# Fused recurrent attention and gated layers: the transposes of a moved behind the state product, and a second buffer for raw r

### Which function is being tuned?

```
for t in range(S):                     # S = 768, B = 4, H = 8, D = 40
    y[:, :, t] = einsum('bhd,bhde->bhe', r_t, state)
    Sa    = einsum('bhde,bhe->bhd', state, a_t)
    state = state * w_t[:, :, None, :] - einsum('bhd,bhe->bhde', Sa, b_t) \
            + einsum('bhd,bhe->bhde', v_t, k_t)
x = y as (B, S, H*D); out = moe2(moe(x))   # the two gated layers
```

### What does the change do?

The four transposes of raw a leave their place ahead of the state product and come after the transposes of the state, in the steps where both a unit and a chunk are present (s = 8 to 23). Raw r gets a second buffer and a semaphore for each, so that r of unit v+2 is requested when unit v has been transposed. The ring of scaled a goes from 10 slots to 9.

```diff
--- before.py
+++ after.py
@@ -15,7 +15,7 @@
 def attention_memory(nc, stage):
 
     P, C, H, D, HP = 128, 32, 8, 40, 64
-    RE, RA, RN, RK, RR, RV = 12, 10, 9, 12, 2, 2
+    RE, RA, RN, RK, RR, RV = 12, 9, 9, 12, 2, 2
     RAW = H * 2 * HP
     t = Tensors()
     with ExitStack() as ctx:
@@ -35,10 +35,11 @@
         t.e_scan = sb("e_scan", [P, 16, C])
         t.r_scan = sb("r_scan", [P, 16, C])
         t.kb_t = sb("kb_t", [P, 2, 4, P])
-        t.raw_r = sb("raw_r", [P, H, HP])
+        raw_r0 = sb("raw_r0", [P, H, HP])
         t.t_pair = sb("t_pair", [P, 2, C, C])
         t.e_t = sb("e_t", [P, RE, 4, 2, 2, C])
         t.a_t = sb("a_t", [P, RA, 2, 2, 4, C])
+        t.raw_r = [raw_r0, sb("raw_r1", [P, H, HP])]
         t.prod = sb("prod", [P, C * C // 8])
         t.x_sb = sb("x_sb", [P, 2, H, D])
         t.kb_n = sb("kb_n", [P, RK, 2, 4, 2, D])
@@ -190,7 +191,7 @@
         k_in = [sem(f"k_in{n}") for n in range(2)]
         b_in = [sem(f"b_in{n}") for n in range(2)]
         first_in = {n: sem(f"first_in_{n}") for n in "wkba"}
-        r_in = sem("r_in")
+        r_in = [sem(f"r_in{n}") for n in range(2)]
         v_in = [sem(f"v_in{n}") for n in range(RV)]
         w_full, a_full, k_full, b_full, r_full = sem("w_full"), sem("a_full"), sem("k_full"), sem("b_full"), sem("r_full")
         kbn_full, g_full = sem("kbn_full"), sem("g_full")
@@ -310,7 +311,7 @@
 
             def load_r(v_):
                 for be in range(2):
-                    sp.dma_start(raw_r[be * HP:(be + 1) * HP, :, 0:D], rows_of(r, 2 * (v_ % 2) + be, v_ // 2)).then_inc(r_in, 16)
+                    sp.dma_start(raw_r[v_ % 2][be * HP:(be + 1) * HP, :, 0:D], rows_of(r, 2 * (v_ % 2) + be, v_ // 2)).then_inc(r_in[v_ % 2], 16)
 
             def load_v(c):
                 for bt in range(B):
@@ -359,9 +360,9 @@
 
             for s in range(NC + LAG + 2):
                 ur = unit(s - 1 - R_LAG)
-                if ur is not None and ur + 1 < NU:
+                if ur is not None and ur + 2 < NU:
                     sp.wait_ge(r_full, ur + 1)
-                    load_r(ur + 1)
+                    load_r(ur + 2)
                 cv = chunk(s - 1 - LAG)
                 if cv is not None and cv + RV < NC:
                     sp.wait_ge(vt_full, cv + 1)
@@ -389,6 +390,8 @@
                         next_a(pair)
                     if u == 3:
                         load_r(0)
+                    if u == 6:
+                        load_r(1)
                 for g in range(SETS):
                     if s != FIRST[g] + LAG - 1:
                         continue
@@ -456,7 +459,8 @@
             for n in "kba":
                 for buf in raw[n]:
                     pool.memset(buf[:, :, :, D:HP], 0.0).then_inc(padded, 1)
-            pool.memset(raw_r[:, :, D:HP], 0.0).then_inc(padded, 1)
+            for buf in raw_r:
+                pool.memset(buf[:, :, D:HP], 0.0).then_inc(padded, 1)
             pool.memset(ident[:], 0.0).then_inc(const_step, 1)
             pool.memset(mask[:], 1.0).then_inc(const_step, 1)
             pool.wait_ge(const_step, 2)
@@ -753,7 +757,7 @@
         @block.tensor
         def _(pe):
             pe.wait_ge(mask_step, 5)
-            pe.wait_ge(padded, 9)
+            pe.wait_ge(padded, 10)
 
             def transposes(bank, tiles):
                 for n, tile in enumerate(tiles):
@@ -813,8 +817,13 @@
                         pe.wait_ge(vt_out, c)
                     wait_raw(pe, "b", b_in, u)
                     transposes(p3[:, 1], four(raw["b"][pair % 2], u % 2)).then_inc(b_full, 1)
-                    wait_raw(pe, "a", a_in, u)
-                    transposes(p2[:, 0], four(raw["a"][pair % 2], u % 2)).then_inc(a_full, 1)
+
+                    def turn_a():
+                        wait_raw(pe, "a", a_in, u)
+                        transposes(p2[:, 0], four(raw["a"][u // 2 % 2], u % 2)).then_inc(a_full, 1)
+
+                    if c is None:
+                        turn_a()
                 if c is not None:
                     if c:
                         pe.wait_ge(z_done, c)
@@ -845,6 +854,8 @@
                         last = transposes(p1[:, be], [z[:, be, 2 * n:2 * n + 2].rearrange("p x d -> p (x d)") for n in range(4)])
                     last.then_inc(s_full, 1)
                 if c is not None:
+                    if u is not None:
+                        turn_a()
                     pe.wait_ge(x_out, 2 * c + 2)
                     pe.wait_ge(x_moved, 2 * c + 2)
                     pe.wait_ge(t_in, T_IN[set_of(units_of(c)[0])[0] + 1])
@@ -881,12 +892,12 @@
                     pe.transpose(cols_bank, gm.rows_raw[:], ident[0:FT + 3 * 2 * FT, 0:FT + 3 * 2 * FT]).then_inc(gm.cols_full, 1)
                 ur = unit(s - R_LAG)
                 if ur is not None:
-                    pe.wait_ge(r_in, 32 * (ur + 1))
+                    pe.wait_ge(r_in[ur % 2], 32 * (ur // 2 + 1))
                     if u is not None:
                         pe.wait_ge(n_done, 2 * u)
                     if c is not None:
                         pe.wait_ge(s_out, c + 1)
-                    transposes(p1[:, 1], [raw_r[:, 2 * h:2 * h + 2].rearrange("p x d -> p (x d)") for h in range(4)]).then_inc(r_full, 1)
+                    transposes(p1[:, 1], [raw_r[ur % 2][:, 2 * h:2 * h + 2].rearrange("p x d -> p (x d)") for h in range(4)]).then_inc(r_full, 1)
                 if u is not None:
                     pe.wait_ge(k_scaled, u + 1)
                     pe.wait_ge(b_scaled, u + 1)
```

### What does the profiler show before the change?

How to read it: one execution, slowest core, us unless ns; L and a number is a source line. 1 busy time by engine, 2 the same in 40 slices (tenths; PEclk the granted TensorE clock), 3 DMA queues, 4 the chain that set the end, 5 groups by cost and what they waited for, 6 DMA issues and landing times.

```text
span 843.0 us, 26664 instructions
## 1 busy us (share of the span) xinstructions
PE 778.6 (92%) x11685; PEld 723.1 (86%) x11685; DVE 533.6 (63%) x802; ACT 395.7 (47%) x545; POOL 298.4 (35%) x548
## 2 busy tenths in 40 slices
PE   5868998899998898898899999999999999999998
PEld 4757887788888786777788999999999999999998
DVE  5995775687787665433458479524795347853485
ACT  2223443445354345454555177711877127671285
POOL 5288883680780888850011200212003020030200
PEclk9897998999999999989999999999999999999999
DMA  8996655666756557347160010100101001100001
GB/s 112 146 134 95 121 103 111 119 107 125 123 95 128 94 118 142 63 90 162 36 200 1 1 39 19 47 1 1 38 20 48 1 1 38 48 19 1 1 1 47
DMA packets 242975, 58.89 MB, mean 70 GB/s; under 512 B 229392, under 2 KB 239020, under 8 KB 242860
## 3 DMA queue, kind: packets, MB, share of 16 engines
q1 hardware_dynamic: 195148, 48.34, 29.2%
q10 hardware_dynamic: 47712, 8.85, 6.5%
HBM read 43.01 MB, written 14.16 MB: 68 GB/s over the span
## 4 chain that ended last, share of the span: by engine, by line
PE 50%; POOL 27%; DMA 7%; SPq 6%; issue 5%; DVE 3%; ACT 2%; ACTq 0%; POOLq 0%; DVEq 0%
PE p L1128 42%; POOL t_pair L501 9%; POOL t_half L498 8%; POOL t_half L501 5%; POOL prod L498 5%; PE p L1220 3%; PE p L760 2%; SPq L412 2%; DMA t_pair<-m_scratch 1%; DMA stage<-in_moe_w_sg_dram 1%; SPq L318 1%; DMA t_pair<-m_more 1%; SPq L286 1%; SPq L377 1%; DMA t_scratch<-t_pair 1%
## 5 line engine op out<-in xcount | busy, mean ns | idle before, releaser
L1443 POOL TENSOR_TENSOR big<-stage,big 128x1024 fp32r<-128x1024 f32 x12 | 28.8, 2397 | 252.3 <-DVE stage L1383 252.3
L1128 PE MATMUL p<-xs,w 128*128 128x384 f32 x560 | 110.1, 335 | 0.0
L1128 PE MATMUL p<-wsg_hi,big 128*128 128x384 f32 x384 | 98.6, 335 | 2.0 <-ACT stage L1282 1.7
L1128 PEld LDWEIGHTS p<-xs,w 128*128 128x128 f32 x560 | 98.5, 188 | 0.3
L498 POOL TENSOR_TENSOR t_half<-t_pair 128x30 f32<-128x30 f32 (+14 forms) x120 | 65.7, 547 | 68.8 <-DMA t_pair<-m_more 38.1
L1128 PE MATMUL p<-wo,big 128*128 128x320 f32 x576 | 87.3, 309 | 0.0
L1128 PEld LDWEIGHTS p<-wo,big 128*128 128x128 f32 x576 | 85.3, 188 | 1.2 <-issue 1.2
L501 POOL TENSOR_TENSOR t_pair<-t_pair,t_half 128x30 f32<-128x30 f32 (+14 forms) x120 | 71.7, 597 | 9.4
L535 ACT ACTIVATE x_sb<-p 32x320 f32<-32x320 f32 x48 | 20.5, 428 | 114.5 <-PE p L827 87.1
L1128 PEld LDWEIGHTS p<-wsg_hi,big 128*128 128x128 f32 x384 | 69.6, 188 | 3.0 <-ACT stage L1282 2.4
L1292 ACT ACTIVATE big<-tmp 128x768 fp32r<-128x768 f32 x16 | 13.6, 848 | 95.5 <-DVE tmp L1403 95.5
(11 more groups left out here) (160 smaller groups left out, 1738.3 us busy)
## 6 DMA issues: line engine op xcount, KB each, us to landing
raw_r<-in_r_dram SPq DMA_DIRECT2D x48, 80.0 KB, 3.6
x_scratch<-y_t ACTq DMA_DIRECT2D x48, 80.0 KB
vp<-in_v_dram SPq DMA_DIRECT2D x88, 40.0 KB, 2.5
out_dram<-stage SPq DMA_DIRECT2D x11, 320.0 KB, 2.3
stage<-in_moe_w_sg_dram SPq DMA_DIRECT2D x6, 384.0 KB, 4.7
tmp<-x_scratch SPq DMA_DIRECT2D x3, 768.0 KB, 4.5
raw_b<-in_b_dram SPq DMA_DIRECT2D x24, 80.0 KB
stage<-in_b_dram SPq DMA_DIRECT2D x20, 80.0 KB, 3.1
```

What stands on the lines that cost most here:

```text
L1128: last = pe.matmul(out_of(p, half), l, r, start=step == 0 and first, stop=step == steps - 1 and not part)
L1443: pool.tensor_tensor(dst, src, hi.bitcast(F32), ALU.subtract).then_inc(sem_, 1)
```

### How fast was the old version?

| | before |
|---|---|
| median of 3 runs | 847.01 us |
| profiled execution, its own time | 844.78 us |
| span of its profile | 843.0 us |
| busy: PE, PEld, DVE, ACT, POOL | 778.6, 723.1, 533.6, 395.7, 298.4 us |
| chain that ended last: PE, POOL, DMA, SP queue | 50%, 27%, 7%, 6% |
| mean granted TensorE clock | 0.964 |

### What was expected?

The loop of GpSimd's inversion, store, reload and next load was taken to set the pace, so most of TensorE's saving would be lost. The sum was 847.0 less about 1.5: 845.5 us, between 840 and 849.5.

### What happened to the run time?

Run time went down by 0.54%.

The kernel after takes 836.98 us (median of 10 runs, 835.87 to 841.50), the kernel before 843.06 us (10 runs, 840.32 to 849.92). The ratio is 0.9946, with a 95% interval of 0.9922 to 0.9971: 0.54% faster, or 4.6 us of 843. The kernel before drifts by more than the gain from one set of runs to the next, so the gain is read from the ratio.

What follows compares the result with a forecast made beforehand.

Steps and rivals of the forecast that it cites:

- a loop that hardly contains TensorE sets the pace: GpSimd inverts four units, the result goes through DRAM, SyncE's queue loads the next set: two loads start 58.2 us apart.
- The slack of 3.1 us: Last unit's masked matrix, TensorE's one entry into the loop: done at 200.62 us, stored only at 203.71 us.
- waits for the inverse: At the product with the reloaded inverse: TensorE arrives about 4 us earlier in each set and waits there instead.
- The tail: After unit 23 there is no a to turn; the tail and the gated layers were claimed unchanged.
- The sum of 15.3 us: The most that the change takes from TensorE's waits, over some three sets: raw r and copied x_sb together.
- 10.9 us for raw r: TensorE's waits for raw r that the change was claimed to take away, over some three sets.
- 4.4 us for the copy of x: TensorE's waits for the copied x_sb, where 0.60 us of a's transposes can stand in the gap.

### Why was the prediction wrong?

The prediction said 845.5 us of 847.0, a gain of 1.5 us or 0.2%, with no change as the likeliest case. Measured are 836.98 us, and a ratio of 0.9946: 0.54%, or 4.6 us, three times the gain forecast. That the time itself lies 3 us under the range (840 to 849.5 us) is in part chance: later runs of the kernel before had a median of 841.58 us and not 847.01, and 847.01 us times the ratio is 842.4 us, inside the range.

**The main cause.** By the ratios the gain is that of the second buffer for raw r. With that part alone the kernel took 838.5 us, ratio 0.9953 (0.9927 to 0.9980), the whole change 0.9946 (0.9922 to 0.9971); with a's turn alone it took 839.7 us, ratio 0.9993 (0.9960 to 1.0026). In the kernel before, in every second step, SyncE's queue spends about 10 us on the twelve requests for k, b and a and asks for raw r only then, though TensorE needs that r in the step that is already running. TensorE waited 8.4 us for raw r in five places between 60 and 330 us, 7.5 us of it in four places behind such requests, 3.1 us at the longest. With two buffers that r has been asked for one step earlier, and none of these waits is left. How much of the gain each part gives is not shown closely: the two intervals overlap, and the medians, 838.5 and 839.7 us, are 1.2 us apart.

**The step that failed: "a loop that hardly contains TensorE sets the pace".** The prediction read the loop of inversion, store, reload and next load as the one limit, 58 us for a set, with the last unit's masked matrix as TensorE's one entry, and let TensorE's savings be lost in waiting for the inverse. The test was to cut the inversions short in both kernels, so that each took 21 us instead of 40. The kernel before then took 838.4 us, ratio 0.9983 (0.9950 to 1.0016), although GpSimd stood idle for 44 us between two inversions. So the inversion's length did not hold that kernel by itself. The next sets were loaded 59.48 and 61.39 us apart, as with whole inversions (58.20 and 61.05 us), because SyncE's queue stores an inverse at a fixed place in its order: one that was done at 106.35 us was stored at 128.63 us. And that order contains TensorE in more places than one: in the kernel before, the queue waited 10.2 us in four other places for masked matrices, which come from TensorE's products, and it reached the store of an inverse only 0.6 to 4.6 us before GpSimd was done. The loop through GpSimd and the order of the queue with TensorE were almost equally long. The change was worth 5.9 us with short inversions (838.4 to 832.51 us), about as much as the 4.6 us with whole ones, where the prediction's picture asks for much more with short ones. Which of the two was later changed from set to set: in the profiled execution of the kernel before, TensorE waited 2.06 us for the inverse at step 20, while at step 24 its gap of 1.08 us ended as VectorE's copy of x (the state product, which the product with the inverse reads) was done.

**The slack of 3.1 us was one place and one execution.** The masked matrix of a unit was done 3.1 us before the queue stored it, and the prediction took this for TensorE's slack against the loop. It was the queue's own time for r and v in that set. It says nothing on the product with the inverse, the other place where the loop and TensorE meet; in the same step TensorE waited 0.34 us there for the copy of x, not for the inverse.

**What was right in it.** Part of the saving did turn into waits for the inverse, which went from 4.9 to 12.0 us between 60 and 330 us, while 8.4 us of waits for raw r went. That fits a gain well under 15.3 us; that it sets the 4.6 us is not shown. The tail was unchanged, 432.9 and 432.7 us from the last chunk's product to the end. And a's turn gives nothing that can be measured.

**Terms that were mis-sized.** The sum of 15.3 us added 10.9 us for raw r and 4.4 us for the copy of x between 140 and 330 us. Both added waits of matmuls and waits of the weight loads ahead of them. For raw r these are the same gaps counted twice: 5.2 us of the matmuls and 5.7 us of the weight loads. For the copy of x the matmuls waited 0.5 us in two places and the weight loads 3.9 us in ten, gaps of 0.3 to 0.5 us that mostly left the matmuls none, so a's turn had next to nothing to fill. The idle time of the matmuls that the change could take there is 5.7 us and not 15.3. In the other direction, a wait of 3.93 us for raw r cost 6.3 us in its step: the granted clock was at 1.00 of full speed ahead of the wait, fell to 0.50 (1.2 of 2.4 GHz) and was back at 1.00 in the stretch from 288 us, 7 us after the wait, and four groups behind the wait took 2.3 us longer than in the execution without it.

The Trainium skill, "TensorE: Matmul & The Clock Gate", Part 1, says that the clock is let through at half rate by default and that activity releases the throttle. The trace agrees for this wait: 0.50 behind an idle stretch of 3.93 us, 1.00 again later. The Trainium skill, "DMA: Bandwidth & Descriptors", Issuing engines are not separate DMA queues, calls the time that a sequencer takes to initiate a DMA usually small relative to the DMA itself. Here one request is small too, 0.87 us on average, against a median of 3.6 us from request to landing for a request of r in the kernel before; but twelve of them took 10.4 us in one queue, and raw r stood behind all twelve.

**Fallen and open.** A rival was that the change gains by a shorter stretch in the queue between one inverse's store and the next set's load, 13.2 us instead of 15.9 us in one set. With short inversions this stretch differed between the two kernels by 1.1 us in three sets together, against a gain of 5.9 us. And with a's turn alone it was 13.0, 16.0 and 14.6 us, against 14.6, 15.9 and 16.0 us in the kernel before, with no gain that can be told from none. So the shorter stretch explains little of the gain, as far as single executions show. Open is in which sets the time is gained: with both parts only from step 20 on the ratio was 0.9974 (0.9941 to 1.0006), with both only up to step 19 it was 0.9980 (0.9949 to 1.0011), and neither can be told from the whole gain or from none. The traces do not settle it: with a's turn alone the one profiled execution waits 12.1 us for raw r and still starts the last chunk's product with the inverse at 407.14 us, where the whole change has 407.10 us and the kernel before 410.10 us. A share of a's turn of up to 0.4% is not ruled out either. The two kernels with short inversions differ by 0.6% with an uncertainty of about 0.5%, so that their gain equals that with whole inversions is possible, not shown.

### What carries over to other kernels?

A chain of waits that names one loop does not make everything else free: where a second order is almost as long, shorten the loop by itself and see whether the time moves, before calling a saving elsewhere lost. If it does not move, see when the result of the shortened work is picked up: here it lay for 22 us until a queue of fixed order reached it. A buffer that is requested only when its last use ends is late by whatever stands ahead of it in the queue, so look at the queue's issue order and at its time there, not at the transfer's size. And when idle time is summed by line, see whether matmul and weight load are both in the sum.

### What did the runs show of the hardware?

- A wait of TensorE can cost more than its length: one of 3.93 us, with the granted clock down to 0.50 behind it, went with a step 6.3 us longer than the same step without it.
- Many requests fill a queue: four requests for 80 KB each took 2.67 to 3.92 us to issue, twelve of them 10.4 us, with the DMA engines busy to 0.77 in that stretch. What limits the issue is not shown.
- Halving the inversion on GpSimd, the engine with the largest share of the chain in this stretch, moved the time by 0.17%, not to be told from nothing, as its result was stored no sooner than the queue's order allowed.
